# One tile of the down projection for the last 64 tokens of two batches, operands split by thirds of a tile

**Profiler page.** The page is one execution under the profiler, slowest core; times in us unless marked ns, Lnnn a source line. Parts: engine busy times, 40 slices in busy tenths (PEclk is TensorE's granted clock), DMA queues, the critical chain, the costliest instruction groups (busy, mean ns, idle before and its releaser), DMA issues.

```text
span 1362.1 us, 32397 instructions
## 1 busy us (share of the span) xinstructions
PE 1167.5 (86%) x13132; PEld 1006.6 (74%) x13132; DVE 879.9 (65%) x1845; ACT 557.3 (41%) x1116; POOL 701.4 (51%) x459
## 2 busy tenths in 40 slices
PE   5575667699889998999799988999899987789989
PEld 4464556577679986787589976777699866668986
DVE  8999897977697789777376789766768320012210
ACT  5556564465443354554243355545432211111111
POOL 5988885777563258665453358655732240020012
PEclk9867666699989999999899999999899989989989
DMA  5643426399644452999334452996324359934411
GB/s 160 235 140 121 139 97 245 109 385 389 229 137 143 155 184 83 367 339 323 114 134 145 153 183 79 370 343 236 136 97 152 123 180 386 389 125 157 160 58 35
DMA packets 127199, 263.41 MB, mean 193 GB/s; under 512 B 8823, under 2 KB 25591, under 8 KB 126784
## 3 DMA queue, kind: packets, MB, share of 16 engines
q1 hardware_dynamic: 118240, 245.35, 51.3%
q0 software_dynamic: 3520, 11.52, 2.4%
q10 hardware_dynamic: 5280, 4.33, 1.0%
HBM read 233.27 MB, written 31.07 MB: 194 GB/s over the span
## 4 chain that ended last, share of the span: by engine, by line
PE 65%; POOL 11%; issue 9%; DVE 5%; ACT 4%; DMA 4%; ACTq 1%; POOLq 0%; DVEq 0%; SPq 0%
PE pA L1061 9%; PE pC L1073 8%; PE psTU L982 5%; PE psTU L998 4%; POOL sc L486 3%; PE psS L973 3%; PE pD L1140 3%; PE pD L1141 3%; PE pD L1142 3%; POOL ex L488 3%; DMA e<-in_w 3%; PE pA L1124 2%; PE pB L1124 2%; PE psS L974 2%; PE pA L1126 2%
## 5 line engine op out<-in xcount | busy, mean ns | idle before, releaser
L486 POOL TENSOR_SCALAR sc<-sc,m 128x576 f32<-128x576 f32 x144 | 250.8, 1742 | 224.2 <-DVE m L772 164.0
L772 DVE MAX8 m<-wk 128x8 f32<-128x576 f32 x432 | 310.3, 746 | 0.1
L781 DVE MATCH_REPLACE8 wk<-m,wk 128x576 f32<-128x576 f32 x288 | 213.9, 743 | 0.0
L488 POOL TENSOR_TENSOR ex<-sc,ex 128x576 f32<-128x576 f32 x144 | 205.5, 1427 | 12.0
L982 PE MATMUL psTU<-cs,ex 128*128 128x128 f32 x720 | 132.3, 316 | 73.3 <-POOL ex L488 64.0
L520 POOL TENSOR_TENSOR al<-a,ah 128x768 fp32r<-128x768 f32 (+1 forms) x40 | 67.0, 1676 | 216.4 <-ACT ah L676 216.3
L982 PEld LDWEIGHTS psTU<-cs,ex 128*128 128x128 f32 x720 | 101.0, 162 | 95.3 <-POOL ex L488 76.1
L772 DVE MAX8 m<-sc 128x8 f32<-128x576 f32 x144 | 108.7, 755 | 85.4 <-ACT sc L563 84.8
L563 ACT ACTIVATE sc<-psS 128x576 f32<-128x576 f32 x144 | 93.7, 651 | 155.5 <-POOL ex L488 98.5
L574 ACT ACTIVATE pT<-psTU 128x640 f32<-128x640 f32 x144 | 101.7, 706 | 131.1 <-PE psTU L982 130.3
L998 PE MATMUL psTU<-vb,pT 128*64 128x65 f32 x2560 | 114.1, 242 | 36.0 <-ACT pT L574 32.4
(11 more groups left out here) (148 smaller groups left out, 2435.5 us busy)
## 6 DMA issues: line engine op xcount, KB each, us to landing
e<-in_w SPq DMA_DIRECT2D x132, 1024.0 KB, 9.2
wh<-wh_scratch SPq DMA_DIRECT2D x48, 512.0 KB, 3.6
wl<-wl_scratch SPq DMA_DIRECT2D x48, 512.0 KB, 4.6
rq<-in_qx SPq DMA_DIRECT2D x32, 320.0 KB, 4.6
rk<-in_kx SPq DMA_DIRECT2D x32, 288.0 KB, 4.2
wh_scratch<-wh SPq DMA_DIRECT2D x12, 512.0 KB, 2.7
wl_scratch<-wl SPq DMA_DIRECT2D x12, 512.0 KB, 4.1
vb<-in_vx SPq DMA_DIRECT2D x16, 325.0 KB, 3.8
```

The lines of the kernel that those rows point to most:

```text
L486: nc.gpsimd.tensor_scalar(sc[n % SB][:, :], sc[n % SB][:, :], m8[n % SB][:, TOPK - 1:TOPK], None, ALU.is_ge).then_inc(mask_ready, 1)
L488: nc.gpsimd.tensor_tensor(ex[n % 2][:, 0:S], sc[n % SB][:, :], ex[n % 2][:, 0:S], ALU.mult).then_inc(probs_ready, 1)
L772: nc.vector.max(m8[n % SB][:, 8 * r:8 * r + 8], (wk[n % 2] if r else sc[n % SB])[:, :]).then_inc(done, 1)
L781: nc.vector.match_replace(out=wk[n % 2][:, :], in_to_replace=m8[n % SB][:, 8 * r:8 * r + 8], in_values=(wk[n % 2] if r else sc[n % SB])[:, ...
```

**Old kernel.**

| | before |
|---|---|
| median of 3 runs | 1366.05 us (1364.19 to 1369.32) |
| the profiled execution, its own time | 1363.95 us |
| its span in the profile | 1362.1 us |
| granted clock of TensorE, mean | 0.92 |
| TensorE (PE) busy | 1167.5 us, 86% |
| VectorE (DVE) busy | 879.9 us, 65% |
| GpSimd (POOL) busy | 701.4 us, 51% |
| ScalarE (ACT) busy | 557.3 us, 41% |
| PE share of the chain that ended last | 65% |

**Reference program.**

```python
# attention: q, k, v (4, 8, 576, 64)
scores = scale * np.matmul(q, k.transpose(0, 1, 3, 2))
kth = np.partition(scores, -top_k, axis=-1)[..., -top_k:-top_k + 1]
scores = np.where(scores >= kth, scores, -1000000000.0)
attn = np.exp(scores - np.max(scores, axis=-1, keepdims=True))
attn = attn / (np.sum(attn, axis=-1, keepdims=True) + 1e-09)
x = np.matmul(attn, v)                       # as (2304, 512)
...
# experts: w1 (8, 512, 1024), w2 (8, 1024, 512)
do_compute = x @ w_skip > 0
e_idx = np.argmax(xc @ w_gate, axis=1)
h = np.maximum(xc[mask] @ w1[e], 0.0)
y[mask] = gate_w[mask, None] * (h @ w2[e])
out[do_compute] = xc + y
...
# gated layer: w_gate, w_val (512, 1536), w_out (1536, 512)
g = x @ w_gate
silu = g * (1.0 / (1.0 + np.exp(-g)))
val = x @ w_val
return (silu * val @ w_out).astype(np.float32)
```

**Change tried.**

`a32`, which holds the output of the gate for one batch, gets 64 columns more. An even batch writes its 576 tokens from column 64 on, an odd one from column 0 on, so that the last 64 tokens of the even batch and those of the odd one after it can stand as one tile of 128. The even batch's projection has four tiles, the odd one's five, of which the last is shared and stored with two DMAs; its first 64 rows belong to the odd batch. The operands are split for a third of a tile (four slices) at once. `DOWN_AT` becomes two lists, one for even batches with 12 parts, one for odd batches with 15; where a window has two parts, one stands ahead of the window's transposes and one behind them, and where it has one, half of it stands on either side. The rounding of part k is still in the window that multiplies part k-2.

```diff
@@ -32,14 +32,15 @@
 DC = DM // P
 EC = FE // P
 FC = FF // P
-HFC = FC // 2
+THIRDS = 3
+PF = FC // THIRDS
 XS = 64
 XT = TOK // XS - 1
 MT = NE + XT
 SLOTS = MT * XS
 NB = TOK // 2
 UNITS = 2 * FC
-KD = 2 * NT
+PAIR_TILES = 2 * NT - 1
 QW = S + D
 HEADS = 2 * CH * HP
 SB = 4
...
@@ -52,8 +53,8 @@
 W_ROUTE, W_RANKS, W_PLACE, W_TURN, W_EXP = 1, 2, 3, 5, 6
 W_LATE = W_EXP + 2 * NE
 W_ADD, W_X, W_GATE = W_LATE + 1, W_LATE + 2, W_LATE + 5
-DOWN_AT = (2, 3, 4, 5, W_EXP + NE, W_LATE, W_LATE + 1, W_LATE + 2, W_LATE + 3, W_LATE + 4)
-HI_AT = (0, 1) + DOWN_AT[:-2]
+DOWN_AT = ((2, 3, 4, 5, W_EXP + NE, W_LATE, W_LATE, W_LATE + 1, W_LATE + 1, W_LATE + 2, W_LATE + 3, W_LATE + 4),
+           (2, 3, 4, 5, W_EXP + NE, W_EXP + NE, W_LATE, W_LATE, W_LATE + 1, W_LATE + 1, W_LATE + 2, W_LATE + 2, W_LATE + 3, W_LATE + 3, W_LATE + 4))
 PAIRS = NE // 2
 WO_AT = range(W_EXP, W_EXP + FC, 2)
 
...
@@ -82,6 +83,41 @@
 
 def rows(t):
     return LAST if t == NT - 1 else P
+
+
+def down_tiles(m):
+
+    return NT - 1 + m % 2
+
+
+def tile0(m):
+
+    return m // 2 * PAIR_TILES + m % 2 * (NT - 1)
+
+
+def part0(m):
+
+    return THIRDS * tile0(m)
+
+
+def column0(m):
+
+    return 0 if m % 2 else LAST
+
+
+def stores(n):
+
+    return 16 * (n + n // PAIR_TILES)
+
+
+def downs_at(m, w):
+
+    return [k for k, at in enumerate(DOWN_AT[m % 2]) if at == w]
+
+
+def splits_at(m, w):
+
+    return [k for k, at in enumerate((0, 1) + DOWN_AT[m % 2][:-2]) if at == w]
 
 
 def build(nc, qx, kx, vx, w9, w1, w2, wg, wv, wo, cst, tri, out):
...
@@ -153,11 +189,11 @@
 
         woh = sb("woh", [P, FC, DM], F32R)
         wol = sb("wol", [P, FC, DM], F32R)
-        a32 = sb("a32", [P, FC, TOK])
+        a32 = sb("a32", [P, FC, TOK + LAST])
         with ExitStack() as r:
             wor = [sb(f"wor{i}", [P, 2, DM], F32, r) for i in range(2)]
-        ah = [sb(f"ah{i}", [P, HFC, P], F32R) for i in range(2)]
-        al = [sb(f"al{i}", [P, HFC, P], F32R) for i in range(2)]
+        ah = [sb(f"ah{i}", [P, PF, P], F32R) for i in range(2)]
+        al = [sb(f"al{i}", [P, PF, P], F32R) for i in range(2)]
         osb = sb("osb", [P, DM])
 
         with ExitStack() as r:
...
@@ -379,9 +409,12 @@
                 sp.dma_start(wl[par][:, :, :, :].rearrange("p a b c -> p (a b c)").bitcast(F32), wld[fc]).then_inc(w_in[par], 16)
 
             def store(m, t):
-                n = NT * m + t
-                sp.wait_ge(o_copied, n + 1)
-                sp.dma_start(out[ds(m * TOK + t * P, rows(t)), :], osb[0:rows(t), :]).then_inc(out_st, 16)
+                sp.wait_ge(o_copied, tile0(m) + t + 1)
+                if t < NT - 1:
+                    sp.dma_start(out[ds(m * TOK + t * P, P), :], osb[:, :]).then_inc(out_st, 16)
+                else:
+                    for i in range(2):
+                        sp.dma_start(out[ds((m - i) * TOK + t * P, LAST), :], osb[i * LAST:(i + 1) * LAST, :]).then_inc(out_st, 16)
 
             def beside(c, w):
                 m = c - 1
...
@@ -401,8 +434,10 @@
                     sp.wait_ge(scattered, 16 * NT * (m + 1))
                     tokens(m, 0)
                     tokens(m, 1)
-                if m and (down_part(w) or 0) % 2:
-                    store(m - 1, down_part(w) // 2)
+                if m:
+                    for k in downs_at(m - 1, w):
+                        if k % THIRDS == THIRDS - 1:
+                            store(m - 1, k // THIRDS)
                 if m == 0 and w - 1 in WO_AT[:-2]:
                     raw(FC + WO_AT.index(w - 1) + 2)
                 if W_EXP <= w < W_LATE:
...
@@ -448,9 +483,9 @@
                                 raw(w // 3 + 2)
                     else:
                         beside(c, w)
-            for t in range(NT):
+            for t in range(down_tiles(CH - 1)):
                 store(CH - 1, t)
-            sp.wait_ge(out_st, 16 * CH * NT)
+            sp.wait_ge(out_st, stores(tile0(CH)))
 
 
         @block.gpsimd
...
@@ -515,10 +550,10 @@
                     pool.indirect_dma_start(yg[t][:, :], None, ys, bass.IndirectOffsetOnAxis(ap=slot[:, t:t + 1], axis=0)).then_inc(gathered[t], 16)
 
             def alo(m, k):
-                n, t, s = KD * m + k, k // 2, k % 2
+                n, t, s = part0(m) + k, k // THIRDS, k % THIRDS
+                col = column0(m) + t * P
                 pool.wait_ge(a_hi, n + 1)
-                nc.gpsimd.tensor_tensor(al[s][:, :, 0:rows(t)], a32[:, s * HFC:(s + 1) * HFC, t * P:t * P + rows(t)], ah[s][:, :, 0:rows(t)],
-                                        ALU.subtract).then_inc(a_lo, 1)
+                nc.gpsimd.tensor_tensor(al[n % 2][:, :, :], a32[:, s * PF:(s + 1) * PF, col:col + P], ah[n % 2][:, :, :], ALU.subtract).then_inc(a_lo, 1)
 
             def beside(c, w):
                 m = c - 1
...
@@ -532,8 +567,9 @@
                     gather(m, range(0, 3))
                 if w == W_LATE + 1:
                     gather(m, range(3, NT))
-                if m and split_part(w - 1) is not None:
-                    alo(m - 1, split_part(w - 1))
+                if m:
+                    for k in splits_at(m - 1, w - 1):
+                        alo(m - 1, k)
 
             for c in range(CH + 1):
                 for w in range(WIN):
...
@@ -668,18 +704,19 @@
                 nc.scalar.activation(th[u % 2][:, :], (pA, pC)[u % 2][:, 0:NB], ACT.Tanh, scale=0.5).then_inc(tanh_ready, 1)
 
             def ahi(m, k):
-                n, t, s = KD * m + k, k // 2, k % 2
+                n, t, s = part0(m) + k, k // THIRDS, k % THIRDS
+                col = column0(m) + t * P
                 if k == 0:
                     act.wait_ge(a_ready, UNITS * (m + 1))
                 wait(act, o_ready, n - 1)
                 wait(act, a_lo, n - 1)
-                nc.scalar.activation(ah[s][:, :, 0:rows(t)], a32[:, s * HFC:(s + 1) * HFC, t * P:t * P + rows(t)], ACT.Copy).then_inc(a_hi, 1)
+                nc.scalar.activation(ah[n % 2][:, :, :], a32[:, s * PF:(s + 1) * PF, col:col + P], ACT.Copy).then_inc(a_hi, 1)
 
             def keep_out(m, t, banks=1):
-                n = NT * m + t
-                act.wait_ge(o_ready, 2 * n + 2)
-                wait(act, out_st, n * 16)
-                nc.scalar.activation(osb[0:rows(t), :], (pD, pB)[t % banks][0:rows(t), :], ACT.Copy).then_inc(o_copied, 1)
+                n = tile0(m) + t
+                act.wait_ge(o_ready, THIRDS * (n + 1))
+                wait(act, out_st, stores(n))
+                nc.scalar.activation(osb[:, :], (pD, pB)[t % banks][:, :], ACT.Copy).then_inc(o_copied, 1)
 
             def beside(c, w):
                 m = c - 1
...
@@ -703,10 +740,12 @@
                             copy_tokens(m, j // 2 + 1)
                     else:
                         relu(m, j)
-                if m and (down_part(w) or 0) % 2:
-                    keep_out(m - 1, down_part(w) // 2)
-                if m and split_part(w) is not None:
-                    ahi(m - 1, split_part(w))
+                if m:
+                    for k in downs_at(m - 1, w):
+                        if k % THIRDS == THIRDS - 1:
+                            keep_out(m - 1, k // THIRDS)
+                    for k in splits_at(m - 1, w):
+                        ahi(m - 1, k)
                 if w == W_LATE:
                     late_experts(m)
                 if w == W_X:
...
@@ -752,11 +791,11 @@
                         beside(c, w)
             ahi(CH - 1, 0)
             ahi(CH - 1, 1)
-            for k in range(KD):
-                if k + 2 < KD:
+            for k in range(THIRDS * down_tiles(CH - 1)):
+                if k + 2 < THIRDS * down_tiles(CH - 1):
                     ahi(CH - 1, k + 2)
-                if k % 2:
-                    keep_out(CH - 1, k // 2, 2)
+                if k % THIRDS == THIRDS - 1:
+                    keep_out(CH - 1, k // THIRDS, 2)
 
 
         @block.vector
...
@@ -896,7 +935,8 @@
                 n = UNITS * m + u
                 dve.wait_ge(g_used, n + 1)
                 dve.wait_ge(v_ready, n + 1)
-                nc.vector.scalar_tensor_tensor(out=a32[:, u // 2, u % 2 * NB:u % 2 * NB + NB], in0=th[u % 2][:, :], scalar=0.5,
+                col = column0(m) + u % 2 * NB
+                nc.vector.scalar_tensor_tensor(out=a32[:, u // 2, col:col + NB], in0=th[u % 2][:, :], scalar=0.5,
                                                in1=(pB, pD)[u % 2][:, 0:NB], op0=ALU.mult, op1=ALU.mult).then_inc(a_ready, 1)
 
             def silu(m, us, part):
...
@@ -1126,21 +1166,20 @@
                         last = nc.tensor.matmul(bank[:, 0:NB], wl[par][:, g, c, :], xh[:, c, tok], start=False, stop=c == DC - 1)
                     last.then_inc(done, 1)
 
-            def down(m, k, part, banks=1):
-                n, t, s = KD * m + k, k // 2, k % 2
-                if part == 0:
+            def down(m, k, fs, banks=1):
+                n, t, s = part0(m) + k, k // THIRDS, k % THIRDS
+                if 0 in fs:
                     if s == 0:
```

(25 more changed lines are left out.)

**Predicted.** It took VectorE to fill the early windows beside attention and TensorE the later ones. Terms -1.8 + 7 - 0.6 - 1 = +3.6 gave about 1370 us, 8 times in 10 between 1357 and 1381.

**Outcome.** Change in run time: +1.4%.

The changed kernel takes 1386.36 us (median of 4 runs, 1382.22 to 1391.28), the kernel before 1367.68 us (median of 4): a ratio of 1.0139, with a 95% interval of 1.0101 to 1.0177. It is slower by 1.4%. The profiled execution took 1391.28 us, the slowest of the four, with a span of 1389.5 us.

A forecast was written before the change was run, and what follows sets the result against it.

The forecast's parts named there:

- stage 2, beside batch 0's projection, -1.8: Beside batch 0's projection: 1 us early gain, 2.8 us for 12 fewer late matmuls, 2 us of waits; in sum -1.8 us.
- stage 3, beside batch 1's, +7: Beside batch 1's projection: 1.5 us early gain, +5.5 us for 24 moved matmuls, 3 us of waits; in sum +7 us.
- stage 4, beside batch 2's, -0.6: Batch 2's projection, without attention: -4 us early, +1.4 for matmuls ahead of the transposes, a bubble of 2; in sum -0.6.
- the last stretch -1: Last stretch: keeps its 180 matmuls, but its first split is a third smaller, so 1 us shorter.
- 72 matmuls fewer, and it depends on where they go: Batches 0 and 2 go from 180 to 144 matmuls: 16.6 us less TensorE work, whose effect depends on the windows.
- Early windows gain little while VectorE fills them: Windows 2 to 5 lose 24 matmuls per stage; with VectorE full, gains of 1 us (batch 0) and 1.5 us (batch 1).
- The late parts lose slack, 2 us beside batch 0's projection: Late windows beside batch 0: GpSimd subtracts a part in the window that multiplies it; waits of 2 us, PSUM bank included.
- 3 us of waits beside batch 1's projection: Late windows beside batch 1: the same lost slack and the tile end with one PSUM bank, 3 us of waits.
- 24 matmuls of batch 1 moved into busy windows cost 5.5 us less 1.5: Batch 1: 24 matmuls go from early windows to later ones that TensorE fills, +5.5 us, against 1.5 us gained early.
- The strongest way to slower, six windows with a wait each, 1377 us: Six tight windows each wait about 2 us for rounding and subtraction, 12 us instead of 5: 1377 us; slower 0.34.
- Faster: the early windows give their matmuls back in full, 1355 us: Early windows gain the full time of their removed matmuls, giving 1355 us; chance of faster 0.28.

**Why the prediction was wrong.**

The measured time, 1386 us, lies above the range; I had forecast no change at 1370 us. The main cause of the slowdown is the lost window between the rounding of an operand and its matmuls. In the late windows (23 and 24 beside an even batch's projection, 23 to 26 beside an odd one's) a part is rounded one window before it is multiplied, so GpSimd subtracts it in the very window that needs it, in one queue with the gathers (the DMAs that fetch the experts' rows) and the mask of attention, and TensorE waits. With that alone put into the kernel before, matmuls untouched, it took 1388.95 us for 1368.47 (+20.5), as much as the change. With the changed kernel's parts spread to one per window, so that each late one is rounded at least two windows ahead, it took 1356.58 (-11.9); and with only the late roundings of that kernel delayed again, 1383.04 for 1365.77 (+17.3).

By stage, forecast and then measured in the two traces: stage 2, beside batch 0's projection, -1.8 and +8.2 us; stage 3, beside batch 1's, +7 and +15.5; stage 4, beside batch 2's, -0.6 and -0.8; the last stretch -1 and -1.4. The error is in stages 2 and 3.

Point by point:

- *72 matmuls fewer, and it depends on where they go.* Right. The count is 13132 before and 13060 after, and yet TensorE's busy time fell by 2.1 us only (1167.5 to 1165.4): it rose by 3.5 us before stage 2, where the change leaves the matmuls alone, and by 11 us from window 7 to window 27 of stage 3, where matmuls were added and more of them ran at the lower clock.
- *Early windows gain little while VectorE fills them: 1 and 1.5 us; 4 us in the stage without attention; 1 us in the last stretch.* Right in kind, and near in size: 1.4, 2.4, 4.2 and 1.4 us, though the first is within the scatter of single traces.
- *The late parts lose slack, 2 us beside batch 0's projection.* The mechanism was right; this term was mis-sized, and it is the step that failed. I priced it as one rounding and one subtraction. But the first subtraction of window 23 stands behind five gathers and a mask, from 674.25 to 683.83 us, that begin only when the last expert's rows are stored. The kernel before multiplies in that gap; the changed one waits 9.54 us there. The sign was in the trace that I had: in stage 4 of the kernel before, TensorE already waits 3.90 us for a subtraction behind the gathers, and I did not carry that over to stage 2. Windows 23 to 27 of stage 2 are 8.5 us longer: 10.7 us of waits for the subtraction where the kernel before has none, 2.4 for the one PSUM bank at the tile boundary in window 22 and 1.2 more ahead of the scores, less 4.6 of waits for the mask and 1.2 of busy TensorE, with nine matmuls fewer. My sum, 2 us of waits less 2.8 for twelve matmuls, had the later windows of this stage 0.8 us shorter.
- *3 us of waits beside batch 1's projection.* Mis-sized as well. Windows 23 to 27 of stage 3 are 12.4 us longer: 3.1 us of waits for the subtraction, 2.2 for the bank, and 7.0 us more of busy TensorE. Of these, 15 more matmuls explain 3.5 (at 0.23 us); most of the rest is the lower clock.
- *24 matmuls of batch 1 moved into busy windows cost 5.5 us less 1.5.* About right: in the kernel with one part per window, without the late waits, stage 3 is 3.3 us longer than before for the same number of matmuls. It is a real cost, but the smaller part.
- *The strongest way to slower, six windows with a wait each, 1377 us.* It was the right rival, priced too low: 12 us of waits, where those for the subtraction and the bank in the two stages come to 18.4, more than half of it in one window.
- *Faster: the early windows give their matmuls back in full, 1355 us.* By its own numbers this comes to about 1360: three times 5.5 us in place of the 6.5 counted.

The lower clock was not in the sum at all. These are stretches of the changed kernel in stage 2 (the third column from the right is the granted clock): TensorE is busy 1.30 of 11.10 us and is granted 0.51; the matmuls that follow the wait run at 0.50, the lower of its two levels (1.2 of 2.4 GHz), and then it is back at 1.00.

```profile
674.00:685.10 11.10, 1.30 (x4) 0.98 (x4) 7.11 (x12) 0.65 (x1) 9.64 (x9) 0.51 0.34 102
685.10:690.60 5.50, 5.44 (x13) 4.18 (x14) 5.50 (x6) 0.00 (x0) 4.35 (x4) 0.50 0.09 34
691.60:699.00 7.40, 6.21 (x48) 4.90 (x47) 3.31 (x7) 3.84 (x8) 3.48 (x3) 1.00 0.41 147
```

In stage 2 this is no part of the loss, though: the clock was at 0.50 before the long wait began, behind the 5.33 us without matmuls ahead of the scores, and the kernel before, with waits of 4.07 and 4.01 us in its window 23, runs at 0.50 there too:

```profile
665.60:668.10 2.50, 2.50 (x7) 1.65 (x5) 0.00 (x0) 0.00 (x0) 1.89 (x3) 0.50 0.36 113
672.30:675.60 3.30, 3.23 (x10) 2.79 (x11) 2.02 (x5) 2.22 (x4) 2.83 (x4) 0.50 0.24 74
```

In windows 23 to 27 of stage 2, 9 projection matmuls of the kernel before are followed by the next one only after 0.43 us, and 10 of the changed kernel. In those of stage 3 it is 8 and 22; the 14 more, at 0.20 us each, are about 2.8 us.

The Trainium skill, "TensorE: Matmul & The Clock Gate", section "Wait — 56ns, not 53.3ns?", gives 426.7 ns from start to start for 512 columns at 1.2 GHz and 215.7 at 2.4. The trace agrees with the first (0.43 us) and has 0.23 us for the second.

What stays open: 5.5 us more in windows 7 to 22 of stage 3. Nine more matmuls there (six in window 14, three in window 22) are 2.1 of them, and the granted clock is 0.98 for 1.00; the rest was not isolated. Nor was the changed kernel tried with its doubled windows and four buffers of each kind, which would keep every matmul where the change put it, nor the shared tile with operands split by halves, which would show what the thirds cost. SBUF has no room for either beside the rest: already the halves, with 4 KB more per partition, leave 96 bytes where a later tile needs 1024. So the slack was given back only together with moved matmuls, and what the doubled windows cost without the late rounding is not shown beyond the waits for the bank.

**What to carry to other kernels.**

When work is cut finer and packed two to a window, look at the distance between producer and consumer in windows, not at the cost of the producer: a part that was ready a window ahead and now is made in the same window waits for everything that stands ahead of it in the producer's queue. Price such a wait from the timeline of that queue in that window, gathers and stalls included, and compare the granted clock of the matmuls behind it with that of the kernel before, which can be low there already. Reordering the shared queue only passed the wait on to the other consumer here (1387.91 us); what helped was rounding earlier, by spreading parts over windows (1356.58 us). More buffers, the other way to it, were not tried.

**What the runs showed of the hardware.**

TensorE's matmuls ran at half speed behind its long waits, in both kernels. In the changed one the granted clock is 0.50 at the scores behind 5.33 us without matmuls, it is 0.50 still after the wait of 9.54 us, and the 12 matmuls behind that start 0.43 us apart, for 0.23 us at 1.00. In the kernel before it is 0.50 soon after a wait of 4.07 us, and again after one of 4.01 us.

GpSimd took its work in the order of the program, ready or not. When it was made to subtract ahead of the gathers and the next mask, a subtraction that waited 4.80 us for its operand held two gathers and the mask behind it, although nothing of the mask depended on it, and TensorE's transposes waited 5.51 us. The Trainium skill, "TensorE: Matmul & The Clock Gate", section "Architectural detail: the array is 16× 32×32, not 1× 128×128", lists GpSimd as "per-Q7 strict FIFO", which means first in, first out on each of its cores; this trace agrees.
